# Attention heads in pairs of nine tiles instead of twice five, with the maxima prepared ten tiles ahead

## The chip, the cores and the metric

The kernel runs on one core of one Trainium2 chip. The metric is the device time of one execution in microseconds; lower is better. The median of three runs of the kernel before is 1031.9 us.

## The reference

Three stages follow each other. The change touches only the first.

```python
def _attn_ref(q, k, v, tau):                     # q, k, v: 4 x 8 heads x 576 x 64, tau = 0.02
    scores = 1/sqrt(64) * q @ k^T                # 576 x 576 per head
    thresh = max(scores, axis=-1) - tau
    scores = where(scores >= thresh, scores, -1e9)
    attn = exp(scores - max(scores))
    attn = attn / (sum(attn, axis=-1) + 1e-9)
    return attn @ v

x = attention output as 2304 tokens x 512
x = (x @ w_a) * (x @ w_b) @ w_out                # d_ff = 1536
h = x @ w_in                                     # 2304 x 1024
e = exp(h - max(h)); solu = h * e / (sum(e) + 1e-9)
out = layernorm(solu) * g_ln @ w_out2            # 2304 x 512
```

## The kernel before

Every product is made in fp32r from split operands. A "high" part is a copy of the fp32 value in the matmul's type, a "low" part is the remainder, and the products high x high, high x low and low x high are added in PSUM.

**The attention stage** takes 32 heads, one after the other. Its two heads of a pair lie beside each other in the output columns. A head has 576 rows, that is four tiles of 128 and one of 64 (`NT` = 5, `rows(t)` gives 128 or 64). For each tile, TensorE does three things in the order in which `step` of the tensor block (L1068) writes them out:

- `scores` (L995): a tile of queries against all keys, four matmuls of 288 columns (L1006, L1007), in PSUM `s_ps` (two banks, one buffer). VectorE takes its row maximum, negated (`score_max`, L767). This runs `SHIFT` = 4 tiles ahead of the rest (`early_tile`).
- `scores_t` (L1010): a tile of keys against all queries, with the row maxima as two extra rows of the operand `qx`, so that the result is the score less the maximum. Four matmuls (L1021, L1022), in `st_ps` (two buffers of two banks).
- `values` (L1025): the masked exponentials times v, three products per tile of 128 keys (high-high, high-low, low-high), two matmuls each (L1042), in `o_ps` (two banks, one buffer). For the short tile of 64 keys the low part of the exponentials lies in the other 64 partitions of `p_hi`, beside a second copy of v, so two products are enough there.

Between them, ScalarE makes the exponential of a `scores_t` tile (`exps`, L551), VectorE sets to zero what lies under the threshold (`mask`, L782), ScalarE copies the high part (`high_probs`, L559), GpSimd forms the low part (`low_probs`, L482). ScalarE copies a finished head from `o_ps` to `head_sb` (`copy_head`, L566). The copy also holds the row of sums, since v has a column of ones.

**The operands of a head** are loaded as `qk_raw`, split by ScalarE (`high_qk`, L538) and VectorE (`low_qk`, L757), and dealt by six DMAs into the four-deep ring `ops` (`deal_high`, `deal_low`, L295 to L307). One of the six writes zeros where the maxima will come (L299). The maxima go from VectorE through ScalarE (`high_max`, L572), GpSimd (`low_max`, L490) and a transpose on VectorE (`turn_max`, L775) to DRAM (`store_max`, L312) and back into `ops` (`load_max`, L317). `scores_t` of the first tile of a head waits for that.

**The order of the work** is written out by hand. Every engine works through its own list strictly in order and waits on semaphores of the others. All attention DMAs are issued by SyncE (SP) from one list as well; its `step` (L353) deals three heads ahead, exchanges the maxima of the next head, loads the operands five ahead and v two ahead, and moves the finished head into `xT` (L324). In `step` of VectorE (L817) the entries of tile t are the maximum of an early tile, then the mask of tile t - 1. `low_qk` comes at t = 0, and ScalarE's `high_qk` for the same head came at t = 3 of the head before. The sums of a pair are spread over 128 partitions (L330), VectorE adds 1e-9 (L788) and inverts (L790), and the inverse goes to DRAM (L335). `normalize` (L796) of the first 384 tokens stands in VectorE's list after tile 4 of head 29; its operand comes by four DMAs (`load_inverse`, L344) issued after the step of head 28.

The **prologue** makes the five early tiles of head 0 and four of head 1 in three PSUM buffers before the first `scores_t`. The **last heads** already run parts of the next stage (`high_x`, `low_x`, `up`). The second and third stages (from about 361 us on) are not touched.

## Time and profile before

| what | value |
|---|---|
| runs of the kernel before | 1030.5, 1031.9, 1032.7 us (median 1031.9) |
| profiled execution: its own time | 1032.2 us |
| profiled execution: span in the trace | 1030.4 us |
| TensorE busy | 986.2 us, 96% of the span |
| VectorE / ScalarE / GpSimd busy | 577.8 / 431.4 / 281.1 us |
| attention stage | from 0 to about 361 us |
| granted TensorE clock | mean 0.995 |

The profiled execution lies 0.3 us above the median of the runs, of which it is one like any other. "Busy" means that an engine had an instruction under way. Matmuls overlap, so TensorE can be busy almost throughout and still start matmuls later than it could. To see that, the starts of its matmuls have to be read. PE is TensorE, PEld its loads of weights, DVE is VectorE, ACT is ScalarE, POOL is GpSimd, SPq the queue of DMA issues on SyncE. The number behind L is the line of the kernel.

### The profile page before, as it was taken

Reading aid. Unit: us, or ns where it says so; the run is one execution under the profiler, and the core shown is the slowest. Engines: PE = TensorE matmul, PEld = TensorE weight load, DVE = VectorE, ACT = ScalarE, POOL = GpSimd, SP = SyncE. Lnnn points to the kernel's source line nnn. Section 1 sums busy time; section 2 is a strip of 40 time slices with the busy share of each in tenths; the row PEclk is TensorE's granted clock in tenths of the full one; section 3 lists DMA queues with packets and bytes.
Section 4 is the critical chain, followed back from the end, with each engine's and each line's share of the span. In section 5 each row is a group of like instructions: output and inputs, shape, how many; then the busy total and the mean of one; then the engine's idle time right before and its main releaser. Section 6 shows DMA issues by size and latency. Waiting matters only on the chain.

```text
span 1030.4 us, 16686 instructions
## 1 busy us (share of the span) xinstructions
PE 986.2 (96%) x5776; PEld 919.2 (89%) x5776; DVE 577.8 (56%) x909; ACT 431.4 (42%) x771; POOL 281.1 (27%) x252
## 2 busy tenths in 40 slices
PE   5999999999999899999999999999999999999998
PEld 4988888888888799999999999999999878888886
DVE  5888988898888854421221321221213576665564
ACT  2777777777777744311211211211213432222321
POOL 1778788778878700000000000000000000000000
PEclk9999999999999999999999999999999999999999
DMA  6556566665655253301001010000020200000000
GB/s 162 131 142 158 138 149 147 146 149 134 152 142 126 70 165 123 93 1 32 0 5 26 0 27 4 0 0 0 0 81 0 82 21 20 20 20 20 31 20 31
DMA packets 51580, 71.34 MB, mean 69 GB/s; under 512 B 14558, under 2 KB 24926, under 8 KB 51548
## 3 DMA queue, kind: packets, MB, share of 16 engines
q1 hardware_dynamic: 51548, 70.95, 26.5%
q8 instruction: 16, 0.26, 0.1%
q14 instruction: 16, 0.13, 0.0%
HBM read 33.25 MB, written 5.32 MB: 37 GB/s over the span
## 4 chain that ended last, share of the span: by engine, by line
PE 74%; DVE 8%; DMA 6%; SPq 5%; issue 5%; POOL 1%; ACT 0%; DVEq 0%; POOLq 0%; ACTq 0%
PE PS L1061 10%; PE PS L1060 10%; PE PS L1059 10%; PE PS L1123 5%; PE PS L1122 5%; PE PS L1121 5%; PE PS L1042 4%; PE PS L1180 3%; PE PS L1182 3%; PE PS L1181 3%; DMA max_dram<-max_turn 3%; PE PS L1156 3%; PE PS L1154 3%; PE PS L1155 3%; PE PS L1006 3%
## 5 line engine op out<-in xcount | busy, mean ns | idle before, releaser
L482 POOL TENSOR_TENSOR p_lo<-prob,p_hi 128x576 fp32r<-128x576 f32 x128 | 188.0, 1473 | 48.7 <-ACT p_hi L559 47.1
L1060 PE MATMUL PS<-x_lo,w_ab_rolled 128*128 128x384 f32 x576 | 192.5, 334 | 0.0
L1059 PE MATMUL PS<-x_hi,w_ab_rolled 128*128 128x384 f32 x576 | 192.5, 334 | 0.0
L1061 PE MATMUL PS<-x_hi,w_ab_rolled 128*128 128x384 f32 x576 | 192.4, 334 | 0.0
L877 DVE TENSOR_TENSOR gate<-gate,PS 128x384 f32<-128x384 f32 x72 | 39.9, 554 | 253.8 <-ACT gate L648 253.8
L648 ACT ACTIVATE gate<-PS 128x384 f32<-128x384 f32 x72 | 35.4, 492 | 269.0 <-PE PS L1061 269.0
L767 DVE TENSOR_REDUCE neg_max<-PS 128x1 f32<-128x576 f32 (+1 forms) x160 | 120.1, 751 | 44.1 <-PE PS L1007 42.3
L782 DVE SCALAR_TENSOR_TENSOR prob<-PS,neg_tau,prob 128x576 f32<-128x576 f32 (+1 forms) x160 | 127.7, 799 | 0.7 <-ACT prob L551 0.7
L559 ACT ACTIVATE p_hi<-prob 128x576 fp32r<-128x576 f32 (+1 forms) x160 | 108.7, 680 | 35.6 <-DVE prob L782 34.2
L551 ACT ACTIVATE prob<-PS 128x576 f32<-128x576 f32 (+1 forms) x160 | 103.1, 644 | 46.9 <-PE PS L1022 46.4
L519 POOL MEMSET halfpow<- 128x1 f32 x1 | 0.1, 98 | 447.0 <-PE PS L1123 447.0
L1021 PE MATMUL PS<-ops 128*128 128x288 f32 (+1 forms) x320 | 98.4, 322 | 18.8 <-DMA ops<-max_dram 14.4
L1006 PE MATMUL PS<-ops 128*128 128x288 f32 (+1 forms) x320 | 97.0, 317 | 17.0 <-DVE neg_max L767 7.1
L1061 PEld LDWEIGHTS PS<-x_hi,w_ab_rolled 128*128 128x128 f32 x576 | 108.1, 188 | 0.0
L1059 PEld LDWEIGHTS PS<-x_hi,w_ab_rolled 128*128 128x128 f32 x576 | 108.1, 188 | 0.0
L1060 PEld LDWEIGHTS PS<-x_lo,w_ab_rolled 128*128 128x128 f32 x576 | 108.1, 188 | 0.0
L1121 PE MATMUL PS<-g_hi,w_od 128*128 128x384 f32 x288 | 96.2, 334 | 0.0
L1123 PE MATMUL PS<-g_hi,w_od 128*128 128x384 f32 x288 | 96.2, 334 | 0.0
L1122 PE MATMUL PS<-g_lo,w_od 128*128 128x384 f32 x288 | 96.2, 334 | 0.0
L1007 PE MATMUL PS<-ops 128*128 128x288 f32 (+1 forms) x320 | 93.4, 305 | 0.0
L1022 PE MATMUL PS<-ops 128*128 128x288 f32 (+1 forms) x320 | 90.4, 297 | 0.0
L1021 PEld LDWEIGHTS PS<-ops 128*128 128x128 f32 (+1 forms) x320 | 57.8, 181 | 35.5 <-issue 16.3
(90 smaller groups left out, 1819.9 us busy)
## 6 DMA issues: line engine op xcount, KB each, us to landing
qk_raw<-qkT_dram SPq DMA_DIRECT2D x32, 288.0 KB, 2.9
ops<-qk_hi SPq DMA_DIRECT2D x62, 144.0 KB
ops<-qk_hi SPq DMA_DIRECT2D x31, 288.0 KB
ops<-qk_lo SPq DMA_DIRECT2D x62, 144.0 KB
v_raw<-v_tiles_dram SPq DMA_DIRECT2D x32, 160.0 KB, 2.3
xT<-head_sb SPq DMA_DIRECT2D x32, 144.0 KB, 2.5
out_dram<-o_sb SPq DMA_DIRECT2D x18, 256.0 KB, 2.0
stage<-inverse_dram SPq DMA_DIRECT2D x20, 192.0 KB, 3.9
```

Source lines behind the costliest of these rows:

```text
L482: pool.tensor_tensor(dst, prob[0:n, r, :], p_hi[0:n, r, :].bitcast(F32), ALU.subtract).then_inc(p_lo_done, 1)
L559: act.activation(p_hi[0:n, r, :], prob[0:n, r, :], ACT.Copy).then_inc(p_hi_done, 1)
L767: dve.tensor_reduce(out=neg_max[0:n, j % 2, t:t + 1], in_=ps[0:n, :, 0:HALF], axis=AX_XY, op=ALU.max, negate=True).then_inc(max_done, 1)
L782: dve.scalar_tensor_tensor(out=e, in0=ps[0:n, :, 0:HALF], scalar=neg_tau[0:n, 0:1], in1=e, op0=ALU.is_ge, op1=ALU.mult).then_inc(mask_done, 1)
L1006: pe.matmul(ps[0:n, b, 0:HALF], qq[:, r, queries], kk[:, r, cols], start=True, stop=False)
L1021: pe.matmul(ps[0:n, b, 0:HALF], kk[:, r, keys], qq[:, r, cols], start=True, stop=False)
L1059: pe.matmul(bank, w[:, 0, :], x_hi[:, k, :], start=(k == 0), stop=False)
L1060: pe.matmul(bank, w[:, 0, :], x_lo[:, k, :], start=False, stop=False)
L1061: ins = pe.matmul(bank, w[:, 1, :], x_hi[:, k, :], start=False, stop=(k == NK - 1))
L1121: pe.matmul(bank, w[:, 0, :], g_hi[:, f % 2, :], start=(f == 0), stop=False)
L1122: pe.matmul(bank, w[:, 0, :], g_lo[:, f % 2, :], start=False, stop=False)
L1123: ins = pe.matmul(bank, w[:, 1, :], g_hi[:, f % 2, :], start=False, stop=(f == NF - 1))
```

## The change

Two heads of a pair are worked through as nine tiles (`SLOTS` = 9). Tiles 0 to 3 belong to the first head, tiles 5 to 8 to the second. Tile 4 (`MID`) holds the last 64 rows of the first head and the first 64 rows of the second. The ring `ops` gets 64 more columns per head, which hold zeros: behind the data of an even head, ahead of the data of an odd one. The shared tile is the sum of two products, each of which is zero in the other head's 64 rows, so `scores` and `scores_t` of the shared tile have eight matmuls and all other tiles four. In `values` each head has five tiles of full height, with three products each. Rows of v that belong to the other head are zero.

The maxima are now taken ten tiles ahead of `scores_t` (one pair and one tile), in the same single buffer `s_ps`. `prob` has three buffers instead of five, `p_hi` and `p_lo` have six. In each list the entries stand at new places. 1e-9 is added with the bias of `copy_head`, whose function is now `Identity` where it was `Copy`, so that L788 and its semaphore go. A deal now waits until the `scores_t` of the pair before in that ring place are done, and the zeros come first of its six DMAs.

```diff
-    AHEAD = 3
-    SHIFT = 4
-    RP = 5
+    PAIRS = heads // PAIR
+    MID = NT - 1
+    SLOTS = 2 * MID + 1
+    WIDE = S + REST
+    RAW = 3
+    RP = 6
...
-        def early_tile(i, j, t):
-            return (i, j + 1, t + SHIFT) if t + SHIFT < NT else (i, j + 2, t + SHIFT - NT)
+        def early_tile(i, e, s):
+            return (*pair_at(i, e + 1), s + 1) if s + 1 < SLOTS else (*pair_at(i, e + 2), 0)
...
+            def deal(i, j):          # SyncE
+                at_least(sp, st_done, number(i - 1, j // 2, MID + 1 if j % 2 == 0 else SLOTS))
+                deal_zeros(i, j)
+                deal_high(i, j)
+                deal_low(i, j)
...
+            def step(i, e):          # SyncE
+                head(deal, i, e + 1, 1)
+                head(store_max, i, e, 1)
+                head(load_max, i, e, 1)
+                head(load_qk, i, e + 3, 0)
+                head(load_v, i, e + 1, 0)
+                head(move_head, i, e - 1, 1)
+                pair(spread_sums, i, e - 1)
+                head(deal, i, e + 2, 0)
+                head(store_max, i, e + 1, 0)
+                head(load_v, i, e + 1, 1)
+                head(load_max, i, e + 1, 0)
+                head(load_qk, i, e + 3, 1)
+                pair(store_inverse, i, e - 1)
+                head(move_head, i, e, 0)
...
             load_qk(0, 2)            # SyncE, prologue
             load_v(0, 0)
+            deal_zeros(0, 2)
+            deal_high(0, 2, qk_hi_done)
+            load_qk(0, 3)
+            deal_low(0, 2)
+            load_v(0, 1)
             store_max(0, 0)
-            load_qk(0, 3)
+            load_qk(1, 0)
             load_max(0, 0)
-            load_v(0, 1)
-            deal_high(0, 2, qk_hi_done)
-            deal_low(0, 2)
-            load_qk(0, 4)
+            load_qk(1, 1)
...
+            step(last - 1, 0)        # SyncE, last pairs
+            step(last - 1, 1)
+            for r in range(2):
+                sp.wait_ge(inverse_out[r], 16 * (LAST_PAIR_OF_CHUNK_0 // 2 + (1 if r == 0 else 0)))
+            load_inverse(0, inverse_first)
+            step(last, 0)
...
+            def step(i, e):          # GpSimd
+                for s in range(SLOTS):
+                    ni, ne = pair_at(i, e + 1)
+                    if s == MID and exists(ni, ne):
+                        low_max(ni, 2 * ne)
+                    if s == SLOTS - 1 and exists(ni, ne):
+                        low_max(ni, 2 * ne + 1)
+                    if s == 1:
+                        split_v(i, 2 * e)
+                    if s == 6:
+                        split_v(i, 2 * e + 1)
+                    if s > 0:
+                        low_probs(i, e, s - 1)
+                    elif not (isinstance(i, int) and 2 * i + e == 0):
+                        low_probs(*pair_at(i, e - 1), SLOTS - 1)
...
-                act.activation(halves(head_sb[:, j % ROLL, :]), o_ps[0:D + 1, :, 0:HALF], ACT.Copy).then_inc(head_out, 1)
+                act.activation(halves(head_sb[:, j, :]), o_ps[0:D + 1, :, 0:HALF], ACT.Identity,
+                               bias=guard[:, 0:1]).then_inc(head_out, 1)
...
+            def step(i, e):          # ScalarE
+                for s in range(SLOTS):
+                    ni, ne = pair_at(i, e + 1)
+                    if s == 3 and not (isinstance(i, int) and 2 * i + e == 0):
+                        pi, pe = pair_at(i, e - 1)
+                        copy_head(pi, 2 * pe + 1)
+                    if s == MID and exists(ni, ne):
+                        high_max(ni, 2 * ne)
+                    if s == SLOTS - 1:
+                        copy_head(i, 2 * e)
+                        if exists(ni, ne):
+                            high_max(ni, 2 * ne + 1)
+                    exps(i, e, s)
+                    if s > 0:
+                        high_probs(i, e, s - 1)
+                    elif not (isinstance(i, int) and 2 * i + e == 0):
+                        high_probs(*pair_at(i, e - 1), SLOTS - 1)
+                    if s == 0:
+                        high_v(i, 2 * e)
+                    if s == 5:
+                        high_v(i, 2 * e + 1)
+                    mi, me = pair_at(i, e + 2)
+                    if s == 1 and exists(mi, me):
+                        high_qk(mi, 2 * me)
+                    if s == 6 and exists(mi, me):
+                        high_qk(mi, 2 * me + 1)
...
-                dve.tensor_scalar(inverse[:, r, :], sum_spread[:, r, :], 1e-9, None, ALU.add).then_inc(sum_guarded, 1)
-                dve.wait_ge(sum_guarded, pair + 1)
-                dve.reciprocal(inverse[:, r, :], inverse[:, r, :]).then_inc(inverse_done, 1)
+                dve.reciprocal(inverse[:, e, :], sum_spread[:, e, :]).then_inc(inverse_done, 1)
...
+            def step(i, e):          # VectorE
+                for s in range(SLOTS):
+                    ei, ee, es = early_tile(i, e, s)
+                    if exists(ei, ee):
+                        score_max(ei, ee, es)
+                    ni, ne = pair_at(i, e + 1)
+                    if s == 0:
+                        turn_max(i, 2 * e + 1)
+                    if s == 5 and exists(ni, ne):
+                        turn_max(ni, 2 * ne)
+                    if s > 0:
+                        mask(i, e, s - 1)
+                    elif not (isinstance(i, int) and 2 * i + e == 0):
+                        mask(*pair_at(i, e - 1), SLOTS - 1)
+                    mi, me = pair_at(i, e + 2)
+                    if s == 2 and exists(mi, me):
+                        low_qk(mi, 2 * me)
+                    if s == 6 and exists(mi, me):
+                        low_qk(mi, 2 * me + 1)
+                    if s == 7 and not (isinstance(i, int) and 2 * i + e == 0):
+                        invert(*pair_at(i, e - 1))
...
+            def product(ps, e, s, weights, moving, done):     # TensorE
+                parts = operands(e, s)                        # two (head, tile, whole) at s == MID, else one
+                for b in range(2):
+                    for n, (r, tile, whole) in enumerate(parts):
+                        own = slice(tile, tile + P)
+                        cols = slice(whole + b * HALF, whole + (b + 1) * HALF)
+                        pe.matmul(ps[:, b, 0:HALF], weights[0][:, r, own], moving[0][:, r, cols],
+                                  start=(n == 0), stop=False)
+                        ins = pe.matmul(ps[:, b, 0:HALF], weights[1][:, r, own], moving[1][:, r, cols],
+                                        start=False, stop=(n == len(parts) - 1))
+                ins.then_inc(done, 1)
...
+            prev = [((1, 0), (1, 1), (1, 2), (2, 0)), ((2, 1), (2, 2), (3, 0), (3, 1)),
+                    ((3, 2), (4, 0), (4, 1), (4, 2))]
+            first = {3: ((0, 0), (0, 1)), 4: ((0, 2), (1, 0)), 5: ((1, 1), (1, 2), (2, 0), (2, 1)),
+                     6: ((2, 2), (3, 0), (3, 1), (3, 2)), 7: ((4, 0), (4, 1), (4, 2))}
+            second = {8: ((0, 0), (0, 1), (0, 2))}
+
+            def step(i, e):          # TensorE
+                final = isinstance(i, int) and 2 * i + e == PAIRS - 1
+                for s in range(SLOTS):
+                    ei, ee, es = early_tile(i, e, s)
+                    if exists(ei, ee):
+                        scores(ei, ee, es)
+                    scores_t(i, e, s)
+                    if s < len(prev) and not (isinstance(i, int) and 2 * i + e == 0):
+                        values(*pair_at(i, e - 1), 1, *prev[s])
+                    values(i, e, 0, *first.get(s, ()))
+                    values(i, e, 1, *second.get(s, ()))
```

The waits that the new lists keep: `scores` of a tile waits for the maximum of the tile before (one buffer), `scores_t` of tile s for the mask of tile s - 2 (two buffers), the first of the `values` of a head for the copy of the head before it (`head_out`, one buffer), `high_probs` and `low_qk` for their inputs. In the prologue ten tiles are made in three buffers instead of nine.

## Rows read from the trace of the kernel before

**Rows 1.** Windows: us, then PE, PEld, DVE, ACT, POOL busy, PEclk, DMA, GB/s
```profile
38.70:330.30 291.60, 272.43 (x1906) 249.75 (x1906) 257.01 (x362) 220.12 (x392) 234.49 (x197) 1.00 0.61 145
```

**Rows 2.** Waits in the same stretch: waiter, what ended it, total us, times, longest
```profile
PEld PS L1021 <- issue: 14.8, 13, 1.5
PE PS L1021 <- DMA ops<-max_dram: 14.4, 18, 1.3
PEld PS L1006 <- DVE neg_max L767: 11.0, 23, 0.6
```

**Rows 3.** Timeline, TensorE alone: start us, us, engine, line, tiles; idle, releaser
```profile
199.90 0.29 PE L1022 MATMUL PS<-ops 128*128 128x288 f32 x1
...
204.80 0.29 PE L1006 MATMUL PS<-ops 128*128 128x288 f32 x1
...
209.39 0.29 PE L1007 MATMUL PS<-ops 128*64 128x288 f32 x1
210.10 0.40 PE L1021 MATMUL PS<-ops 128*128 128x288 f32 x1 [0.41 <-DMA ops<-max_dram]
```

**Rows 4.** Groups, VectorE, stretch of Rows 1: count, busy us, mean ns, idle
```profile
L782 DVE SCALAR_TENSOR_TENSOR prob<-PS,neg_tau,prob 128x576 f32<-128x576 f32 x113 | 90.2, 798 | 0.0
L767 DVE TENSOR_REDUCE neg_max<-PS 128x1 f32<-128x576 f32 x112 | 84.1, 751 | 25.2 <-PE PS L1007 25.0
L757 DVE TENSOR_TENSOR qk_lo<-qk_raw,qk_hi 128x576 fp32r<-128x576 f32 x27 | 37.9, 1404 | 0.0
...
L788 DVE TENSOR_SCALAR inverse<-sum_spread 128x9 f32<-128x9 f32 x13 | 12.5, 960 | 0.0
```

**Rows 5.** Timeline, all engines: how one engine's end starts the next
```profile
203.35 0.29 PE L1007 MATMUL PS<-ops 128*128 128x288 f32 x1
...
203.68 0.76 DVE L767 TENSOR_REDUCE neg_max<-PS 128x1 f32<-128x576 f32 x1 [0.36 <-PE PS L1007]
...
205.15 0.65 ACT L566 ACTIVATE head_sb<-PS 65x576 f32<-65x576 f32 x1 [0.21 <-PE PS L1042]
...
206.20 0.81 DVE L782 SCALAR_TENSOR_TENSOR prob<-PS,neg_tau,prob 128x576 f32<-128x576 f32 x1
...
207.04 0.69 ACT L559 ACTIVATE p_hi<-prob 128x576 fp32r<-128x576 f32 x1
...
207.63 0.67 ACT L538 ACTIVATE qk_hi<-qk_raw 128x576 fp32r<-128x576 f32 x1
```

**Rows 6.** Timeline: the low part of a head with GpSimd idle, and beside it
```profile
21.03 0.74 DVE L757 TENSOR_TENSOR qk_lo<-qk_raw,qk_hi 128x576 fp32r<-128x576 f32 x1
...
210.49 1.43 POOL L482 TENSOR_TENSOR p_lo<-prob,p_hi 128x576 fp32r<-128x576 f32 x1 [1.15 <-ACT p_hi L559]
...
211.12 1.41 DVE L757 TENSOR_TENSOR qk_lo<-qk_raw,qk_hi 128x576 fp32r<-128x576 f32 x1
```

**Rows 7.** Timeline, the DMA queue of SyncE, one deal and one exchange of maxima
```profile
201.64 0.48 SPq L295 DMA_DIRECT2D ops<-qk_hi  x1
...
204.90 0.60 SPq L307 DMA_DIRECT2D ops<-qk_lo  x1
205.77 0.65 SPq L312 DMA_DIRECT2D max_dram<-max_turn  x1
...
207.84 0.27 SPq L317 DMA_DIRECT2D ops<-max_dram  x1
```

**Rows 8.** Timeline: first stall, loads of the inverse sums, stall of the last heads
```profile
23.58 0.58 PE L1006 MATMUL PS<-ops 128*128 128x288 f32 x1 [2.73 <-DMA ops<-qk_lo]
...
325.45 2.66 SPq L344 DMA_DIRECT2D inverse_first<-inverse_dram  x4
...
339.18 0.40 PE L1021 MATMUL PS<-ops 128*128 128x288 f32 x1 [2.85 <-DVE prob L782]
```

**Rows 9.** Windows around the two places where the granted clock fell (columns as Rows 1)
```profile
23.60:27.00 3.40, 3.40 (x13) 3.09 (x14) 1.48 (x2) 1.12 (x2) 0.00 (x0) 0.50 0.89 247
337.60:341.00 3.40, 1.82 (x11) 1.78 (x12) 2.86 (x5) 1.84 (x5) 1.08 (x1) 0.88 0.00 0
```

More of the change, by code:

```diff
@@ L1044, in values @@
-                    if part == last:
+                        ins = pe.matmul(o_ps[0:D + 1, b, 0:HALF], v[:, side, t, :], p[:, r, b * HALF:(b + 1) * HALF],
+                                        start=(t == 0 and part == 0), stop=(t == NT - 1 and part == 2))
+                    if part == 2:
                         ins.then_inc(pv_done, 1)
```

477 lines of the change are left out of this document (200 added, 277 removed).

## The prediction, made before the change was run

> **What bounds the kernel now.** I read the page's busy shares first, then windows of the attention stage, then the waits, then starts of matmuls. The reader is to see that TensorE is busy in 272.4 of 291.6 us between the copy of head 0 and that of head 28, with the clock at its upper level of 2.4 GHz (granted clock 1.00) [rows 1]. So a head takes 291.6 / 28 = 10.41 us and a pair 20.83 us. Busy is not full, though: from the start at 199.90 to the one at 204.80 lie 37 matmuls without a wait, 4.90 / 37 = 0.1324 us each [rows 3]. A head has 20 matmuls of scores, 20 of scores_t and 28 of values, 68 in all (1906 / 28 agrees [rows 1]). They need 68 x 0.1324 = 9.00 us, and 1.41 us per head are lost. The waits say where: scores_t of a head's first tile stood 14.4 us for the maxima from DRAM and 14.8 us as "issue", the same place by the timeline (209.39 to 210.10), together 29 of the 39 us lost. Another 11.0 us went in waits for the maximum of a tile [rows 2, 3]. TensorE's list sets the pace, and the late maxima are its largest stall. VectorE is close behind, 257 of 291.6 us [rows 1].
>
> **The change, part by part.**
>
> TensorE's own work. A pair now has 8 x 4 + 8 = 40 matmuls of scores, 40 of scores_t (as before, since the shared tile needs eight) and 2 x 5 x 3 x 2 = 60 of values where it had 56. That makes 140 for 136: 140 x 0.1324 = 18.54 us against 18.01, so 0.53 us per pair more. The floor is 18.54, and the whole gain available is 20.83 - 18.54 = 2.29 us a pair.
>
> The maxima. Ten tiles ahead, that is over 18 us. The store to load_max takes 2.3 us from issue start to landing plus issue (205.77 to 208.11), and the first scores_t came 2 us later [rows 7, 3], 4.3 us in all. In the new list of SyncE the store for the first head of the next pair stands behind the deal that follows tile 4's scores_t, so it goes out about tile 7 and lands before the next pair begins. The stall of about 2 us per pair goes, and I take the whole of it.
>
> VectorE. Nine maxima and nine masks for ten of each save 0.75 + 0.80 us per pair [rows 4], the add of 1e-9 another 0.96, most of which is waiting. All of it is off the path unless VectorE is late, which decides below. ScalarE and GpSimd lose one exponential, one copy and one low part per pair, off the path too.
>
> What is late next. I walk the new lists with these hand-overs [rows 5]: last matmul of scores started to maximum started 0.33 us, mask ended to ScalarE's copy of it 0.03, next ScalarE instruction 0.59 after the start of that copy, maximum ended to matmul about 0.05, and instructions of one engine overlap by some 0.08. An unhindered tile takes 16 x 0.1324 = 2.12 us on TensorE (tiles 7 and 8: 14 matmuls, 1.85).
>
> Tile 6 holds the new knot. In this tile VectorE has the mask of tile 5 and right behind it low_qk of a coming head. ScalarE forms the input of that low_qk (high_qk) in the same tile, behind its copy of the same masked tile. In the kernel before, high_qk came about two tiles ahead of its low_qk. Counted from TensorE's start of tile 6: the maximum starts at 3 x 0.13 + 0.33 = 0.73, the mask runs 1.40 to 2.20, ScalarE's copy starts at 2.23, high_qk runs 2.82 to 3.49 and low_qk can start at 3.52. VectorE has stood idle for 1.3 us. GpSimd got the copy at 2.91 and, after its split of v, is in a low part from about 3.25 to 4.68.
>
> Beside GpSimd low_qk lasts 1.40 us on average [rows 4], with GpSimd idle 0.74. At 211.12 it started inside a GpSimd instruction that ended at 211.92, and ended itself 0.61 after that, at 212.53 [rows 6]. So I let it end at 4.68 + 0.61 = 5.3. The Trainium skill ("SBUF — State Buffer", on the shared port pair) says that a VectorE instruction with two SBUF inputs and a GpSimd one that reads SBUF exclude each other for a whole instruction. By that rule, the trace agrees. By the mean of rows 4 alone it would end at 4.9 and the pair be 0.4 us shorter.
>
> The maximum of tile 7's score then runs 5.2 to 5.96, and scores of tile 8 start at 6.0. TensorE had ended tile 7 at 2.12 + 1.85 = 3.97: 2.0 us lost. The mask of tile 6 runs 5.9 to 6.7, and scores_t of tile 8 starts at 6.75 and ends issuing at 7.38, with 0.1 lost. ScalarE copies that mask from 6.73 and only then, from 7.32 to 7.97, the finished first head out of the single `o_ps`. The values of the second head wait for it until 8.05: 0.65 lost. With restarts (a first matmul after a wait costs 0.1 more, 210.10 to 210.33 instead of 0.13), tiles 6 to 8 take 8.95 us where 44 matmuls need 5.83, so 3.1 us are lost.
>
> Tile 3 holds the small one: its scores are eight matmuls, so its maximum starts 0.5 us later, right after the other low_qk (there high_qk comes a tile earlier, and nothing is waited for). scores_t of tile 4 is 0.25 us late.
>
> The copy with a bias. No row shows this form. The copy without takes 0.65 us [rows 5]. I bound it between 0.65 and 1.1 and take 0.65, the nearest row: 0 to 0.45 us per pair on the path in tile 8.
> The Trainium skill ("ScalarE: Activation LUTs", on instruction cost) gives about 93 ns for a bias from memory; by that estimate the sum would be 1.3 us longer.
>
> SyncE. The ring now is dealt late: the deal of an odd head waits for the last scores_t of the pair before, stands behind move_head (which waits for the copy in tile 8) and must land before tile 3. Six DMAs take 201.64 to 205.50 = 3.9 us of issue [rows 7], and some 2 us to land: 5.9 us from about 0.3 us before tile 0, against 6.4 us. It fits by 0.7 us. Nothing is added, with a bound of 0 to 0.8 us per pair if the DMAs (61% busy [rows 1]) land late. The deal of the even head has over 2 us to spare thanks to the knot.
>
> Per pair: 18.54 + 3.1 + 0.25 = 21.9 us against 20.83, that is +1.06. Fourteen pairs have a low_qk at tile 6 (pairs 0 to 13): +14.8 us.
>
> The beginning: in the kernel before, the second tile stood until 23.58 for the deal of head 2 [rows 8]. Now that deal precedes the store of the first maxima, so the first scores_t comes some 2.5 us later, and the stall behind it mostly goes. Then head 3 is dealt just ahead of tile 3. I take +2, bounds -1 and +5. More memsets on GpSimd end before the operands of head 0 are there: nothing.
>
> The end: pair 14 loses only the copy wait but has the 2.66 us of load_inverse [rows 8] ahead of its last deal, which was in no one's way before (+1.6 after the 0.7 of slack). The stall for normalize (2.85 us [rows 8]) stays. I take 0, bounds -3 and +3.
>
> Sum, against the profiled execution's own 1032.2 us: 1032.2 + 14.8 + 2 + 0 = 1049.0 us. Its own time lies 0.3 us above the median, so 1049 for the median too.
>
> **The rivals.**
>
> A, faster: the detour in tile 6 is covered. If low_qk's delay did not reach TensorE (because high_qk is done sooner than I read from the lists), tile 8 keeps only the copy wait and a pair takes 18.54 + 0.25 + 0.7 + 0.1 = 19.6 us: 14 x -1.2 = -17, so 1017. For it speaks that VectorE is 12% idle [rows 1]; against it that the orders of both lists are fixed. It decides at 1.1 us: VectorE may start the maximum of tile 7 up to 2.12 + 1.04 = 3.2 after tile 6's start before TensorE waits, and I have 5.2. Chance 0.13.
>
> B, the knot without GpSimd in the way: low_qk runs from 3.52 in 0.74 us, the maximum starts at 4.2, and a pair is 1.0 us shorter (20.9): 1032.2 + 1 + 2 = 1035. All 27 steady ones but few were long [rows 4], which speaks against it. Chance 0.12.
>
> C, TensorE's clock falls or the deals land late. At both places where the granted clock fell to 0.5, the lower level of 1.2 GHz, TensorE had just stood for 2.7 and 2.85 us [rows 8, 9]; in rows 1, with stalls up to 1.5 us [rows 2], it never did. The new stalls of 2.0 and 0.65 us lie 1.4 us apart, between these. If it falls in half the pairs, some 14 matmuls each go at 0.24 us instead of 0.13: 7 x 1.5 = 10 us; late deals at 0.8 us x 14 = 11 us. Either gives about 1060. Chance 0.17.
>
> D, the change does not do what it says: the maxima are still waited for, since their store stands behind a deal and a load of v that itself waits for GpSimd. At 1 us per pair this gives 1063. For it speaks the length of that queue, against it some 1.6 us of slack. Chance 0.08.
>
> **How the numbers follow.** The forecast as worked out, 1042 to 1056, has 0.50. The predicted time is its middle, 1049. The range takes in B and C and leaves out A and the far end of C and D: 1030 to 1066. A change of under 0.2% (2 us) can't be told from none: faster takes A and the low side of B, 0.15; the same takes 0.05; slower the rest, 0.80.
>
> **What would show each step.** Per pair: 140 matmuls; no wait of L1021's successor for ops<-max_dram; VectorE's low_qk in every second case idle about 1.3 us before it with ScalarE's high_qk as releaser, then a wait of TensorE of about 2 us for the maximum before tile 8, and 0.65 us for head_sb. The copies of the heads 20.83 us apart before should lie 21.9 us apart. Waits for ops<-qk_lo at tile 3 would show C or a tighter queue than I think, waits for the maxima D. A pair under 20.8 us proves the walk wrong, and if the idle time before low_qk is short it failed at its first step.

## The result, and the profile after

The kernel after takes 1070.78 us (median of four runs, 1069.29 to 1073.48) against 1031.97 us before. The ratio is 1.0381, with an interval of 1.0356 to 1.0406. It is 3.8% slower. The direction was as forecast, the size was not: 1049 was predicted, and 1070.8 lies outside the range of 1030 to 1066.

The profiled execution took 1069.29 us (span 1067.1), its granted clock was 0.976 on average where it had been 0.995. The page of the kernel after, TensorE's part (busy time, and its share and clock in 40 slices):

```profile
PE 1001.3 (94%) x5840; PEld 943.0 (88%) x5840; DVE 543.4 (51%) x862; ACT 415.1 (39%) x739; POOL 252.4 (24%) x242
...
PEclk8999998899999999999999999999999999999999
```

VectorE, ScalarE and GpSimd all have less to do, as intended. TensorE's granted clock (PEclk, in tenths of full speed) shows 8 in the first slice and in two more of the attention stage (the seventh and eighth, 160 to 213 us); the page of before had 9 in all. The waits of the kernel after, from 60 to 300 us, a stretch of some ten and a half pairs (columns as in rows 2). One stall of TensorE can stand in two rows, once for the matmul (PE) and once for the load of its weights (PEld), so the two are not added:

```profile
PEld PS L1057 <- DVE neg_max L820: 21.9, 11, 2.2
PE PS L1057 <- DVE neg_max L820: 18.9, 10, 1.9
DVE qk_lo L811 <- ACT qk_hi L582: 14.6, 11, 1.3
PE PS L1094 <- issue: 4.9, 8, 0.7
PEld PS L1057 <- DMA ops<-qk_lo: 1.0, 1, 1.0
```

No wait for `ops<-max_dram` is left, so the largest stall of [rows 2] is gone. In its place, once a pair, `low_qk` waits for `high_qk` 1.3 us, TensorE waits for a tile's maximum 1.9 us, and the values of the second head stand 0.7 us (read as "issue"; in the timeline it is `copy_head`). The same place in the timeline of all engines, from tile 6 to the start of tile 0 of one pair:

```profile
179.58 1.40 POOL L523 TENSOR_TENSOR p_lo<-prob,p_hi 128x576 fp32r<-128x576 f32 x1
...
179.80 1.80 DVE L811 TENSOR_TENSOR qk_lo<-qk_raw,qk_hi 128x576 fp32r<-128x576 f32 x1 [1.33 <-ACT qk_hi L582]
...
181.53 0.74 DVE L820 TENSOR_REDUCE neg_max<-PS 128x1 f32<-128x576 f32 x1
...
182.33 0.40 PE L1057 MATMUL PS<-ops 128*128 128x288 f32 x1 [1.93 <-DVE neg_max L820]
...
183.71 0.72 ACT L609 ACTIVATE head_sb<-PS,guard 65x576 f32<-65x576 f32 x1
...
184.52 0.71 PE L1094 MATMUL PS<-p_hi,v_hi 128*65 128x288 f32 x2 [0.67 <-issue]
...
185.99 0.44 PE L1057 MATMUL PS<-ops 128*128 128x288 f32 x1
```

The first six rows are the walk through tile 6 of the prediction. The last row is not in it: this matmul takes 0.44 us where one of its kind takes 0.29 in [rows 3], and the matmuls behind it start 0.24 us apart instead of 0.13. The windows of the kernel after show it (columns as in rows 1). The first three rows follow that place, the others are whole pairs, from the copy of one even head to the next, and the last one is all thirteen pairs from head 0 to head 26:

```profile
184.40:187.80 3.40, 3.28 (x14) 3.24 (x15) 0.85 (x2) 1.23 (x4) 2.55 (x3) 0.50 0.41 89
187.80:191.20 3.40, 3.40 (x18) 3.30 (x17) 1.27 (x4) 1.69 (x3) 1.48 (x2) 0.60 0.92 221
191.20:194.60 3.40, 3.40 (x28) 3.40 (x27) 2.77 (x5) 2.45 (x5) 1.99 (x2) 1.00 0.01 2
...
45.77:67.94 22.17, 19.71 (x141) 18.52 (x140) 16.07 (x24) 14.79 (x27) 14.63 (x13) 0.99 0.55 139
...
183.71:208.47 24.76, 22.16 (x141) 21.14 (x140) 16.14 (x24) 14.70 (x28) 14.65 (x13) 0.84 0.49 122
...
301.71:324.05 22.34, 19.68 (x141) 18.58 (x140) 16.46 (x24) 14.72 (x27) 14.66 (x13) 0.99 0.55 140
...
45.77:347.11 301.34, 268.96 (x1822) 254.67 (x1820) 212.35 (x300) 191.43 (x340) 190.66 (x169) 0.94 0.53 130
```

A pair takes 301.34 / 13 = 23.18 us on average, where 21.9 was forecast and 20.83 measured before. The granted clock is 0.94 over the stretch: with levels of 1.2 and 2.4 GHz, 2 x 0.06 x 301 = 36 us of it are at the lower level. [Rows 1] had 1.00 over the same part of the work. Of the thirteen pairs two show 0.99 and take 22.17 and 22.34 us; the others show 0.84 to 0.98 and take 22.78 to 24.76.

In short windows the granted clock falls ten times in these thirteen pairs. Five falls begin ahead of the second stall (the one for the copy), 0.4 to 1.4 us after the long stall has ended, three in the second stall, and two within 0.4 us behind it. The pair above is one of the five: from 183.85 to 184.10, where TensorE has only begun to wait for the copy, the granted clock is 0.50 already. It is plainest in the pair before, with 0.50 from 159.80 to 163.20:

```profile
159.48 0.40 PE L1057 MATMUL PS<-ops 128*128 128x288 f32 x1 [1.91 <-DVE neg_max L820]
...
159.86 0.44 PE L1057 MATMUL PS<-ops 128*128 128x288 f32 x1
...
160.86 0.72 ACT L609 ACTIVATE head_sb<-PS,guard 65x576 f32<-65x576 f32 x1
...
161.68 0.71 PE L1094 MATMUL PS<-p_hi,v_hi 128*65 128x288 f32 x2
```

In two other pairs TensorE stood for 1.93 and 0.67 us, up to 138.62 and up to 302.54, and the clock did not fall at all: it is 1.00 from 136.42 to 142.00 and from 300.34 to 306.00. So one stall of 1.8 to 1.9 us is at times enough (by itself, or with what went before it), and the same pair of stalls is at times not. What decides between them no run here shows.

So two things had to be told apart: is the rest of the loss the clock alone, or is something late that the slower matmuls hide?

### The profile page after: what moved, and what is told of

The parts are those of the page before. It is cut to its first block, busy times and chain, and to the rows that moved or that the text cites. A ratio compares the mean times of both kernels' runs of the same rounds, so it can differ in the third digit from the quotient of the medians.

```text
span 1067.1 us, 16652 instructions
## 1 busy us (share of the span) xinstructions
PE 1001.3 (94%) x5840; PEld 943.0 (88%) x5840; DVE 543.4 (51%) x862; ACT 415.1 (39%) x739; POOL 252.4 (24%) x242
## 4 chain that ended last, share of the span: by engine, by line
PE 80%; issue 7%; DVE 4%; ACT 3%; DMA 2%; SPq 2%; POOL 2%; DVEq 0%; ACTq 0%; POOLq 0%
PE PS L1111 9%; PE PS L1112 9%; PE PS L1113 9%; PE PS L1094 8%; PE PS L1057 7%; PE PS L1059 5%; PE PS L1177 5%; PE PS L1176 5%; PE PS L1178 5%; PE PS L1235 3%; PE PS L1237 3%; PE PS L1236 3%; PE PS L1211 3%; PE PS L1209 3%; PE PS L1210 3%
## 5 line engine op out<-in xcount | busy, mean ns | idle before, releaser
L523 POOL TENSOR_TENSOR p_lo<-prob,p_hi 128x576 fp32r<-128x576 f32 x144 | 207.3, 1440 | 131.8 <-ACT p_hi L602 131.5
L1057 PE MATMUL PS<-ops 128*128 128x288 f32 x640 | 192.6, 320 | 47.7 <-DVE neg_max L820 29.2
L1059 PE MATMUL PS<-ops 128*128 128x288 f32 x640 | 185.2, 308 | 0.0
L1057 PEld LDWEIGHTS PS<-ops 128*128 128x128 f32 x640 | 129.2, 202 | 61.4 <-DVE neg_max L820 36.4
L820 DVE TENSOR_REDUCE neg_max<-PS 128x1 f32<-128x576 f32 x144 | 108.6, 756 | 92.8 <-PE PS L1059 91.6
L1059 PEld LDWEIGHTS PS<-ops 128*128 128x128 f32 x640 | 129.5, 202 | 0.0
L602 ACT ACTIVATE p_hi<-prob 128x576 fp32r<-128x576 f32 x144 | 98.4, 683 | 72.1 <-DVE prob L834 68.7
L595 ACT ACTIVATE prob<-PS 128x576 f32<-128x576 f32 x144 | 93.2, 647 | 65.3 <-PE PS L1059 63.4
L834 DVE SCALAR_TENSOR_TENSOR prob<-PS,neg_tau,prob 128x576 f32<-128x576 f32 x144 | 115.2, 801 | 2.8 <-ACT prob L595 2.8
L1094 PE MATMUL PS<-p_hi,v_hi 128*65 128x288 f32 x320 | 72.1, 308 | 9.2 <-issue 8.9
```

The lines of the kernel that those rows point to most:

```text
L523: pool.tensor_tensor(p_lo[:, r, :], prob[:, s % RAW, :], p_hi[:, r, :].bitcast(F32), ALU.subtract).then_inc(p_lo_done, 1)
L820: dve.tensor_reduce(out=neg_max[:, e, s:s + 1], in_=ps[:, :, 0:HALF], axis=AX_XY, op=ALU.max, negate=True).then_inc(max_done, 1)
L834: dve.scalar_tensor_tensor(out=p, in0=ps[:, :, 0:HALF], scalar=neg_tau[:, 0:1], in1=p, op0=ALU.is_ge, op1=ALU.mult).then_inc(mask_done, 1)
L1057: pe.matmul(ps[:, b, 0:HALF], weights[0][:, r, own], moving[0][:, r, cols], start=(n == 0), stop=False)
L1059: ins = pe.matmul(ps[:, b, 0:HALF], weights[1][:, r, own], moving[1][:, r, cols], start=False, stop=(n == len(parts) - 1))
L1094: ins = pe.matmul(o_ps[0:D + 1, b, 0:HALF], v[:, side, t, :], p[:, r, b * HALF:(b + 1) * HALF], start=(t == 0 and part == 0), stop=(t == N ...
```

## The experiments

Each ratio is to the kernel before, run on the same chip.

**The knot undone (e1).** `high_qk` of the second head goes one tile up, so that `low_qk` in tile 6 finds its input.

```diff
-                    if s == 6 and exists(mi, me):
+                    if s == 5 and exists(mi, me):
                         high_qk(mi, 2 * me + 1)
```

> The changed kernel with one thing moved: ScalarE forms the high part of the second coming head in tile 5 instead of tile 6, so that VectorE's low part in tile 6 finds it ready. Theory K (the knot in tile 6 makes the long stall, and the long stall makes the clock fall): VectorE's idle time of 1.3 us before the low part goes, TensorE's wait of 1.9 us before tile 8 shrinks to under 0.5 us, the clock falls in none or one of the pairs instead of 12, a pair takes about 20 us instead of 23.2, and the time is 1069 - 14 x 3.2 = about 1024 us, below the kernel before. Rival N (the nine-tile work itself, with its eight-matmul tile and four more matmuls a pair, and the late deals cost the time): the time stays above 1055 us.

Measured: 1034.02 us, ratio 1.0010 (1.0000 to 1.0021). One moved line brings back 0.037 of the ratio, some 38 us. Its window from the copy of head 2 to that of head 26, and its waits from 60 to 300 us:

```profile
65.87:310.86 244.99, 233.69 (x1684) 221.82 (x1683) 187.71 (x277) 177.37 (x313) 182.28 (x157) 1.00 0.59 148
```

```profile
PEld PS L1057 <- DMA ops<-qk_lo: 6.6, 11, 1.0
PE PS L1094 <- issue: 5.8, 12, 0.6
PEld PS L1057 <- DVE neg_max L820: 4.6, 11, 0.6
```

A pair takes 244.99 / 12 = 20.42 us, the clock stays at 1.00, and no wait of `low_qk` for `high_qk` is left. The knot is thus the cause of the slowdown, together with the falls of the clock that followed from it. But 1024 us was expected here, and the kernel is not at the 1017 of rival A either, which is the same situation. TensorE now waits for `ops<-qk_lo` in nearly every pair: the deals are late without the knot too. In one pair it stood far longer, in the timeline:

```profile
322.65 0.42 PE L1057 MATMUL PS<-ops 128*128 128x288 f32 x1 [3.67 <-DMA ops<-qk_lo]
```

That is the deal that stands behind `load_inverse`, and the one place of the attention stage, after its beginning, where the clock fell in this kernel.

**The stalls filled (e2).** Everything of the kernel after stays, but TensorE is given work for the time in which it stands: 14 matmuls into columns of `o_ps` that nobody reads, after the values of tile 7. The copy waits for them, since it reads the same banks. So what the clock costs shows by itself.

```diff
                     values(i, e, 1, *second.get(s, ()))
+                    if s == 7 and exists(*pair_at(i, e + 1)):
+                        for _ in range(14):
+                            ins = pe.matmul(o_ps[:, 0, HALF:HALF + 224], qq[:, 2 * e + 1, P:2 * P],
+                                            kk[:, 2 * e + 1, P:P + 224], start=True, stop=True)
+                        ins.then_inc(filled, 1)
...
                     if s == SLOTS - 1:
+                        if exists(ni, ne):
+                            act.wait_ge(filled, 2 * i + e + 1)
                         copy_head(i, 2 * e)
```

> The changed kernel with 14 matmuls of 224 columns, whose results nobody reads, right after the values of tile 7, where TensorE stood 1.9 us. The knot stays, only TensorE is no longer idle in it. It splits the loss into stall and clock. Theory K: the granted clock stays at 1.00 throughout the steady part, the copies of even heads lie about 22.2 us apart (what the two pairs without a fall took) instead of 23.2, and the time falls by about 14 us, to 1055 us. Rival S (the stall alone costs 23.2 a pair, the falls lie beside it): no change, 1068 to 1072 us, or more.

Measured: 1062.28 us, ratio 1.0279 (1.0258 to 1.0300). A kernel with 14 more matmuls per pair is 0.0102 of the ratio faster, some 10 us. Its windows and waits:

```profile
47.81:340.89 293.08, 276.00 (x2004) 262.18 (x2002) 213.59 (x300) 191.22 (x339) 190.78 (x169) 1.00 0.54 134
```

```profile
DVE qk_lo L814 <- ACT qk_hi L583: 14.6, 11, 1.3
...
PE PS L1097 <- issue: 7.1, 11, 0.7
PEld PS L1060 <- DMA ops<-qk_lo: 6.2, 9, 1.6
```

The clock is 1.00, as expected, and a pair takes 293.08 / 13 = 22.54 us, 0.64 less. The 22.2 us a pair and 1055 us that were expected with it did not come. The knot is untouched (14.6 us of waits before `low_qk`, as after). And a wait that the kernel after hardly had is there: `ops<-qk_lo` in nine of the ten pairs, where it was one. One of them in the timeline, with the deal that it waits for. It is one of the longer ones, which come in every second pair from 160 us on:

```profile
252.14 0.54 SPq L365 DMA_DIRECT2D xT<-head_sb  x1
...
252.83 0.19 PEld L1060 LDWEIGHTS PS<-ops 128*128 128x128 f32 x1
...
253.21 0.66 SPq L323 DMA_DIRECT2D ops<-zeros  x1
...
256.52 0.82 SPq L340 DMA_DIRECT2D ops<-qk_lo  x1
...
259.92 0.19 PEld L1060 LDWEIGHTS PS<-ops 128*128 128x128 f32 x1 [0.75 <-DMA ops<-qk_lo]
```

Tile 0 of the pair began at 252.83. The deal started 0.4 us after that, was issued from 253.21 to 257.34 (4.1 us) and had landed by 259.9, 2.6 us later. The prediction had it start 0.3 us before tile 0 and land after 5.9 us. It came 1.5 us later than that, and the slack had been put at 0.7. From the start of `move_head` to that of the deal SyncE takes 1.07 us here, where its loop turns, and 0.65 in the pairs between, where the deal is less late (22.30 us for the pair before this one, 22.80 for this one).

**The deal first (e10).** e2, and `move_head` of the even head goes behind the deal of the odd one instead of ahead of it, so that the deal no longer waits for the copy in tile 8.

```diff
                 head(deal, i, e + 1, 1)
+                head(move_head, i, e - 1, 0)
                 head(store_max, i, e, 1)
...
                 pair(store_inverse, i, e - 1)
-                head(move_head, i, e, 0)
```

> e2 (the knot with the filler matmuls, clock at its upper level) with the deal of the odd head issued ahead of the move of the even head. It measures the term that the prediction set to nothing: how late the deals are in the changed kernel once the clock doesn't hide it. Theory: the waits for ops<-qk_lo (10.1 us in e2 between 60 and 330 us) fall under 2 us and a pair goes from 22.5 to about 21.9 us, the prediction's own sum; 14 x 0.6 = 8 us less than e2, 1054 us. Rival (the DMAs are slow to land, not late to start): as e2, 1062 us.

Measured: 1054.18 us, ratio 1.0207 (1.0180 to 1.0234). Its windows and waits:

```profile
45.96:332.36 286.40, 273.31 (x2004) 262.38 (x2002) 213.63 (x300) 191.43 (x339) 191.18 (x169) 1.00 0.55 137
```

```profile
DVE qk_lo L815 <- ACT qk_hi L584: 14.6, 11, 1.3
PEld PS L1098 <- issue: 9.4, 11, 0.9
```

No wait for `ops<-qk_lo` is left, and a pair takes 286.40 / 13 = 22.03 us. Over these thirteen pairs this is the kernel that the prediction described: the knot at its full size, no fall of the clock, no late deal. Its forecast was 21.9 a pair and 1049 in all. The 5 us above 1049 lie partly in these pairs (0.13 each) and partly outside them: TensorE still waits 3.39 us at 343.89 for the last deal, behind `load_inverse`, and the beginning is longer than forecast.

**The bias left out (e3).** `copy_head` as the `Copy` of the kernel before. The 1e-9 in the denominator is left out.

```diff
-                act.activation(halves(head_sb[:, j, :]), o_ps[0:D + 1, :, 0:HALF], ACT.Identity,
-                               bias=guard[:, 0:1]).then_inc(head_out, 1)
+                act.activation(halves(head_sb[:, j, :]), o_ps[0:D + 1, :, 0:HALF], ACT.Copy).then_inc(head_out, 1)
```

> The changed kernel with the copy of a head as a plain Copy again; the 1e-9 is left out of the sums altogether. The copy should go from 0.72 to 0.65 us; it lies on the path once a pair, in tile 8. Theory K: 16 x 0.07 = 1 us faster, 1069 us, not to be told from no change unless the phase of the clock's falls shifts. If the bias had cost more than its duration shows, the time would fall by 5 us or more.

Measured: 1067.74 us, ratio 1.0340 (1.0318 to 1.0362). That is 0.0041 of the ratio less than after, some 4 us, with intervals that overlap. The copy itself explains one: 0.72 us in the timeline above against 0.65 in [rows 5], 0.07 x 15 = 1.1. Most of the rest lies where the clock fell. The thirteen pairs, from 45.54 to 343.48 us, take 297.94 us for 301.34, and the clock fell eight times in them where it had fallen ten times, with five pairs at 0.99 or 1.00 for two (0.981 in the mean of the whole execution for 0.976). Whether the bias or chance made the difference isn't shown. As a test of the bias it is inconclusive, beyond showing that the bias is not where the 20 us went.

**The copy's bias alone, in the kernel before (e4).** The smallest part of the change by itself: 1e-9 is added in `copy_head`, and L788 goes.

```diff
-                act.activation(halves(head_sb[:, j % ROLL, :]), o_ps[0:D + 1, :, 0:HALF], ACT.Copy).then_inc(head_out, 1)
+                act.activation(halves(head_sb[:, j % ROLL, :]), o_ps[0:D + 1, :, 0:HALF], ACT.Identity,
+                               bias=guard[:, 0:1]).then_inc(head_out, 1)
...
-                dve.tensor_scalar(inverse[:, r, :], sum_spread[:, r, :], 1e-9, None, ALU.add).then_inc(sum_guarded, 1)
-                dve.wait_ge(sum_guarded, pair + 1)
-                dve.reciprocal(inverse[:, r, :], inverse[:, r, :]).then_inc(inverse_done, 1)
+                dve.reciprocal(inverse[:, r, :], sum_spread[:, r, :]).then_inc(inverse_done, 1)
```

> The kernel before with one part of the change alone: 1e-9 is added with the head's copy (Identity with a bias) and VectorE's add of it is gone. In the trace of before that add took 0.96 us in the steady part, 13 times beside GpSimd, and the maximum behind it was late once a pair: a stall of 0.5 us there. Theory K: about 0.4 us less per pair, 6 us in all, 1026 us. Rival: the freed time is swallowed by the wait for the maxima that follows at the next head, 1031 to 1033 us.

Measured: 1027.91 us, ratio 0.9946 (0.9928 to 0.9963), a gain of some 5 us. The add of 1e-9 was [rows 4] 0.96 us of VectorE's list in each pair, and in the kernel before, where VectorE was busy in 257 of 291.6 us, a third of that reached TensorE (5 / 16 = 0.3 us a pair). The stall for the maxima is another matter. It stays in this kernel, and grows: 17.7 us as the wait of `scores_t` for `ops<-max_dram`, for 14.4 in [rows 2]. So the rival was right in part, some of the freed time is lost there.

**Three repairs on top of e1.** e5 moves `load_inverse` behind the last deal, the exchange of maxima for the second head of pair 14 and a load of v. e6 adds to that: `copy_head` of the first head is issued in tile 7 behind that tile's `exps`, ahead of the `high_probs` that waits for a mask. e7 adds the deal order of e10. The first cut below is e5's, the second e6's.

```diff
-            def step(i, e):
+            def step(i, e, between=lambda: None):
...
                 head(load_v, i, e + 1, 0)
-
+                between()
...
+            def first_inverse():
+                for r in range(2):
+                    sp.wait_ge(inverse_out[r], 16 * (LAST_PAIR_OF_CHUNK_0 // 2 + (1 if r == 0 else 0)))
+                load_inverse(0, inverse_first)
+            step(last, 0, first_inverse)
```

```diff
                     if s == SLOTS - 1:
-                        copy_head(i, 2 * e)
                         if exists(ni, ne):
                             high_max(ni, 2 * ne + 1)
                     exps(i, e, s)
+                    if s == SLOTS - 2:
+                        copy_head(i, 2 * e)
```

> e1 with the four loads of the first inverse sums issued after the last exchange of maxima instead of ahead of the last deal of pair 14. In e1 TensorE stood 3.7 us for ops<-qk_lo at 322.65, and the pair took 24.7 us. Theory: that stall goes and the pair takes 20.5 to 21 us; 1034.0 - 3.9 = 1030 us. Rival: the normalize of the first tokens then waits for these loads, and the time stays at 1034 us.

> e5 with the copy of the first head moved ahead of the high part of tile 6 on ScalarE, so that it starts when the values of tile 7 end. In e1 TensorE stood 0.5 to 0.6 us a pair (and lost 0.1 by restarts) for this copy. Theory: that wait of L1094 goes and the pair shrinks by 0.65 us, 16 x 0.65 = 10 us, to 1020 us. Rival: the late deals of SyncE, which then meet an earlier tile 3, take 0.65 us back: ops<-qk_lo rises by as much and the time stays above 1026 us (but the deals start after the copy too, so they should come earlier as well).

> e6 with the move of the even head issued behind the deal of the odd head instead of ahead of it, so that this deal no longer waits for the copy in tile 8. Theory: the waits for ops<-qk_lo at tile 3, 14.3 us in e1 between 60 and 330 us (of them 3.7 the one stall), go below 2 us, a pair comes to 18.9 to 19.2 us, and the time falls by another 10 us from e6. Rival (the landing of the DMAs, not their issue, is late): the waits stay.

Measured: e5 1028.59 us, ratio 0.9981 (0.9971 to 0.9990); e6 1024.35, 0.9944 (0.9927 to 0.9961); e7 1016.62, 0.9863 (0.9847 to 0.9880). The 3.7 us stall is gone in e5. e6 takes away the wait for the copy, 5.8 us of TensorE's waits in e1, but gains 4 us where 10 were expected: TensorE's waits for the deal go from 4.2 us in e5 to 9.4, so the next wait takes most of its place, and the time lies between the expectation and its rival. The waits for the deal in e6 and then in e7, 60 to 300 us:

```profile
PE PS L1059 <- DMA ops<-qk_lo: 9.4, 12, 1.2
```

```profile
PE PS L1060 <- DMA ops<-qk_lo: 4.0, 8, 0.7
```

The deal of the odd head was no longer held by the copy, but by what SyncE has ahead of it. One pair in the timeline of e6, where the copy ran from 184.42 to 185.16:

```profile
185.86 0.36 SPq L375 DMA_DIRECT2D inverse_dram<-inverse  x1
186.36 0.53 SPq L364 DMA_DIRECT2D xT<-head_sb  x1
...
187.43 0.66 SPq L322 DMA_DIRECT2D ops<-zeros  x1
```

`move_head` went out 1.2 us after its input was there, and the deal 1.07 us after `move_head`. e7 starts the deal earlier and gains 8 us, but 4 us of waits stay, where I had expected under 2. In its timeline SyncE issues `load_v`, `load_max`, `load_qk` and `store_inverse` without a pause, from 181.37 to 183.31, and then the deal, at 183.86 where its loop turns (the weights then wait 0.96 us at 190.71) and at 203.39 in the next pair (0.36 us). So this queue is what stands ahead of the deal; that moving it would remove the waits was not tried.

**An earlier load at the start (e8).** e7, with `load_qk(0, 2)` ahead of the deal of head 1 in SyncE's prologue.

```diff
+            sp.wait_ge(first_ops, FIRST_OPS)
+            load_qk(0, 2)
             deal_zeros(0, 1)
             deal_high(0, 1, qk_hi_done)
             deal_low(0, 1)
-            load_qk(0, 2)
             load_v(0, 0)
```

> e7 with the load of head 2 issued ahead of the deal of head 1 in the prologue instead of behind it. In the changed kernel the tenth early tile stood 3.1 us for ops<-qk_lo until 22.22. Theory: head 2 is dealt some 3 us earlier and the copies of all heads shift by 2 to 3 us; 2 to 3 us less than e7. Rival: the exchange of the first maxima, behind the same deal, or the deal of head 3 at 31.84 sets the first pair anyway, and nothing is gained.

Measured: 1016.89 us, ratio 0.9869 (0.9852 to 0.9885), no difference from e7. The stall at head 2's deal went, and the stall at head 3's took its place. In the timeline of e7, and then of e8:

```profile
22.78 0.37 PE L1060 MATMUL PS<-ops 128*128 128x288 f32 x1 [2.29 <-DMA ops<-qk_lo]
...
32.39 0.37 PE L1060 MATMUL PS<-ops 128*128 128x288 f32 x1 [1.47 <-DMA ops<-qk_lo]
```

```profile
30.48 0.37 PE L1061 MATMUL PS<-ops 128*128 128x288 f32 x1 [3.12 <-DMA ops<-qk_lo]
```

**Nine tiles ahead (e9).** e7, with the maxima one pair ahead instead of one pair and one tile. The operands of a coming pair are then needed a whole tile later. The exchange of the maxima moves by one tile in each list (`high_max`, `low_max`, `turn_max`), and the prologue loses one tile.

```diff
-            return (*pair_at(i, e + 1), s + 1) if s + 1 < SLOTS else (*pair_at(i, e + 2), 0)
+            return (*pair_at(i, e + 1), s)
```

> e7 with one size changed: maxima nine tiles ahead instead of ten, with the steps of their exchange placed one tile later. The shared tile's scores, which need the deal of the odd head, then come in tile 4 instead of tile 3 (2.1 us more slack), those of an even head in tile 0 instead of tile 8. Theory (what is left over the floor in e7 is mostly the deals, late by 0.8 us a pair): the 10 us of waits for ops<-qk_lo between 60 and 330 us go, a pair comes from 19.75 to about 19.0 us, and the time falls by 8 to 10 us, to 1007 us. Rival: the maxima, a tile later, are waited for at the first tile of a pair (ops<-max_dram), and the time stays near 1016 us or rises.

Measured: 1011.11 us, ratio 0.9791 (0.9769 to 0.9812), 0.007 of the ratio less than e7, which is 7 us where 8 to 10 were expected. No wait for `ops<-qk_lo` is left from 60 to 300 us, and one for `ops<-max_dram`, of 0.4 us. A pair takes 19.33 us. The wait for the second head's copy (4.8 us, its row is shown with those of e11) is the largest that is left to TensorE.

**Both copies first (e11).** e9, and the copy of the second head goes from tile 3 to tile 2, behind `exps`.

```diff
-                    if s == 3 and not (isinstance(i, int) and 2 * i + e == 0):
-                        pi, pe = pair_at(i, e - 1)
-                        copy_head(pi, 2 * pe + 1)
...
                     exps(i, e, s)
+                    if s == 2 and not (isinstance(i, int) and 2 * i + e == 0):
+                        pi, pe = pair_at(i, e - 1)
+                        copy_head(pi, 2 * pe + 1)
```

> e9 with the copy of the second head of a pair moved on ScalarE as well, from ahead of tile 3's exponential to right behind tile 2's, ahead of the high part of tile 1. In e9 TensorE stood 0.4 to 0.5 us a pair (186.16) for this copy, since the values of tile 3 now come 0.53 us sooner. Theory: that wait goes, a pair comes from 19.33 to about 18.7 us, and the time falls by 8 to 9 us, to 1002 to 1003 us. Rival: the high part of tile 1, now 0.7 us later, holds up the low part on GpSimd and the values, and the time stays at 1011 us.

Measured: 1009.07 us, ratio 0.9771 (0.9758 to 0.9785). It is the fastest version, 2.3% faster than the kernel before. The gain over e9 is 0.002 of the ratio, 2 us, where 8 to 9 were expected, and the two intervals overlap. TensorE's largest wait in e9, the waits of e11, 60 to 300 us, and the window of e11 from the copy of head 2 to that of head 28:

```profile
PE PS L1095 <- issue: 4.8, 12, 0.4
```

```profile
ACT head_sb L611 <- PE PS L1095: 4.5, 18, 0.4
PEld PS L1058 <- issue: 4.1, 10, 0.6
PEld PS L1058 <- DVE neg_max L822: 1.6, 6, 0.3
```

```profile
59.38:308.31 248.93, 247.18 (x1822) 240.77 (x1821) 196.50 (x298) 191.04 (x336) 197.57 (x170) 1.00 0.63 155
```

TensorE's wait for the copy is gone, and smaller ones of `scores` and `scores_t` (both L1058) stand where it was. A pair takes 248.93 / 13 = 19.15 us. With 18.54 as the floor from the prediction, 0.6 us of the 2.29 available are left.

## Why the prediction was right in direction and wrong in size

**Right: the floor and the maxima.** TensorE issues 1822 / 13 = 140 matmuls a pair. The stall for the maxima went whole. Its size was misread, though: the 14.8 us of "issue" and the 14.4 us for the maxima in [rows 2] are rows of PEld and of PE for largely the same stalls (the load of weights of 199.66 and the matmul of 199.67 wait together), and their sum of 29 is more than the 19 us in which TensorE had nothing under way in [rows 1]. The stall was about 1 us a pair, not 2. That did no harm, since the sum was built on the floor.

**Right: the knot in tile 6, row by row.** VectorE idle 1.33 us before `low_qk` (1.3 forecast), TensorE idle 1.93 before tile 8 (2.0), the values of the second head 0.67 later (0.65). `low_qk` ended 0.62 us after GpSimd's instruction (181.60 after 180.98; the walk had 0.61, from [rows 6]). The Trainium skill ("SBUF — State Buffer", on the shared port pair) has the two engines exclude each other for a whole instruction; the trace fits that nearly, since those 0.62 us are not far from the 0.74 that `low_qk` takes with GpSimd idle [rows 6]. That the knot is the cause is shown by e1, which moves one line and gets 38 us back; its size is shown by e10, with 22.03 us a pair against the forecast 21.9. Of the 0.13 between them 0.07 is the copy, 0.72 us for 0.65. The Trainium skill ("ScalarE: Activation LUTs", on instruction cost) gives about 93 ns for a bias from memory; the trace has 0.07 us, for a copy of 65 x 576.

**Wrong, first term: the clock.** The forecast itself had it stay up; the rival C had it fall in half the pairs, for 10 us. The step that failed was the reading of [rows 1, 2, 9]: falls behind stalls of 2.7 and 2.85 us, none behind 1.5, so stalls of 2.0 and 0.65 were given to the safe side. It fell ten times in thirteen pairs, five of them behind the long stall of 1.8 to 1.9 us alone. Filling the stalls took 0.64 us a pair and 0.0102 of the ratio away, 10 us. With an interval of about 0.002 on either ratio that is 7 to 13 us.

**Wrong, second term: the deals.** "It fits by 0.7 us. Nothing is added" was the step. The deal came 1.5 us later than in that sum, 0.7 in its start (0.5 of it because `move_head` and the step of 1.07 us behind it take longer than the walk had; the copy ended 0.81 us ahead of tile 0 and not 0.98) and 0.8 in its length (issue 4.1 us for 3.9, landing 2.6 for 2). The size that its bound named, 0.8 a pair, is about what the row in e2 shows (0.75 for the weights); on average it was 22.54 - 22.03 = 0.51 us a pair, and 0.0072 of the ratio or 7 us between e2 and e10. The knot is not the reason: without it, in e1, TensorE waits for the deals as often (11 times, 6.6 us for the weights, for 9 times and 6.2 in e2).

**Wrong, the way the two were joined.** Rival C said "either gives about 1060". Both came: the falls follow from the knot's stalls, and the late deals would have come in any case. A case with both, at 1049 + 10 + 11 = 1070, was missing. That this sum meets the measured 1070.8 is partly luck. The 10 stood for seven falls at 1.5 us, and ten came; the 11 stood for 0.8 us a pair, and 0.51 was measured. Nor are the two independent, since slow matmuls hide a late deal. In the order of the repairs a pair is 21.9 forecast, 0.13 in the knot, 0.51 for deals and 0.64 for the clock. These are differences between runs, so they add up to 23.18 by construction; with the deal moved and the stalls left open, which was not run, the split could come out another way. Times 14 the excess of 1.28 is 18 us of the 20 between 1049 and the profiled 1069.3.

**Wrong by little: beginning and end.** The copy of head 1 came at 54.49 us for 48.64, 5.9 later, where the forecast gives 2 and the share of pair 0, 3.1 in all. TensorE waited for a deal twice where it had waited once [rows 8], and the last deal behind `load_inverse` cost 2.4 us where 1.6 was taken. The timeline of the kernel after:

```profile
22.22 0.37 PE L1057 MATMUL PS<-ops 128*128 128x288 f32 x1 [3.12 <-DMA ops<-qk_lo]
...
31.84 0.37 PE L1057 MATMUL PS<-ops 128*128 128x288 f32 x1 [1.46 <-DMA ops<-qk_lo]
...
348.48 3.34 SPq L384 DMA_DIRECT2D inverse_first<-inverse_dram  x4
...
359.02 0.37 PE L1057 MATMUL PS<-ops 128*128 128x288 f32 x1 [2.42 <-DMA ops<-qk_lo]
```

**The rivals.** A, B and D did not come. A's claim on the size of the knot was tested by e1: without it the pair is 20.4 and not 19.6, and the waits show late deals, which A left out as well; that they are all of the 0.8 us isn't shown. e7 has about the time of A (ratio 0.9863), but it also lacks the copy's wait, which A kept; that the two meet is chance.

**What stays open.** Why the clock falls behind some stalls of 1.9 us and not behind others, and with it what e3 gained beyond the 0.07 us of a copy. Whether the queue ahead of the deal makes the 4 us of waits in e7 (e9 removed them by needing the operands later). I also did not try the change's ten tiles with a queue of its own for the deals.

## What to carry to other kernels

When every engine works through a fixed list, write beside each entry when its input is ready, across engines: a producer placed in the same tile as its consumer on another engine costs its whole chain in each round, and one line here was 3.7% of the kernel. Look further ahead only as far as the operands of the early work arrive; one tile less of lookahead was faster here (e9). A transfer that fits by less than the uncertainty of its own start and length is a term of the sum, not nothing. And when a stall is forecast, price a fall of the clock with it, and the case in which both come.

## What the runs showed that was not expected

- **The clock fell behind short stalls.** Behind a stall of 1.8 to 1.9 us and one of up to 0.7, 1.5 us apart, it fell in most pairs, and half of the ten falls began ahead of the second. In two pairs it did not fall behind the same two, nor in the kernel before behind stalls up to 1.5 us [rows 1, 2]. Work without use in the stall (e2) made the kernel 10 us faster.
- **A fall can hide a late transfer.** In the kernel after, parts of tiles 8 and 0 ran with matmuls 0.24 us apart in most pairs (into tile 1 behind 184 us), and waits for `ops<-qk_lo` came to one in 240 us. With the clock up (e2) they were nine. The two waits for a deal that the steady part of the kernel after does have, at 146.66 and, of 0.36 us for the weights, at 309.93, stand in the two pairs whose stalls brought no fall. The profile at the lower clock did not show the next bottleneck.
- **The cost of the lower clock is far below its time.** Some 36 us of the thirteen pairs were at the lower level, where matmuls started 0.24 us apart and not 0.13: that alone would be up to 18 us. Filling the stalls gave back 0.64 x 13 = 8 us, since the late deals then came to the front; clock and deals together (e10) were 1.15 x 13 = 15 us. Another way to read it is inside the kernel after: its two pairs at 0.99 take 22.26 us on average, the eleven others 23.35.
